# Attention, an expert layer pair and a range guard in one kernel: the query side on VectorE, merged cosine and sine products, whole rows kept between stages, one range pass less

### Which function is being tuned?

```python
def attn(q, k, v, a_re, a_im):                     # B=4, H=8, S=768, D=48
    mag = np.sqrt(a_re * a_re + a_im * a_im)
    scale = np.minimum(mag, 0.999) / (mag + 1e-06)
    a_re_n, a_im_n = (a_re * scale, a_im * scale)
    for t in range(S):
        ar, ai = (a_re_n[:, :, t, :, None], a_im_n[:, :, t, :, None])
        new_re = ar * S_re - ai * S_im
        new_im = ar * S_im + ai * S_re
        kv = np.einsum('bhd,bhe->bhde', k[:, :, t], v[:, :, t])
        S_re, S_im = (new_re + kv, new_im)
        y[:, :, t] = np.einsum('bhd,bhde->bhe', q[:, :, t], S_re)
    return y

def moe(x, w_in, w_out):                           # 3072 tokens, 384 -> 2048 -> 384
    h = x @ w_in
    return (h * np.cos(h)) @ w_out

def moe2(x, w_gate, w_output_gate, w1, w2):        # 8 experts, the best one for each token
    logits = x @ w_gate
    e_idx = np.argmax(logits, axis=1)
    ...
    out[mask] = gate_w[mask, None] * eom[mask, e, None] * (np.maximum(x[mask] @ w1[e], 0.0) @ w2[e])

moe2(moe(rows(attn(q, k, v, a_re, a_im))))         # rows: (B*S, H*D) = (3072, 384)
```

### What was edited?

It makes five edits. The query side moves from GpSimd to VectorE, behind the key side of the same tile. On both sides the product by the cosine and the product by the sine become one instruction of 128x768, which reads its first operand twice by a broadcast. The pass over `a_im` for its largest absolute value goes; the largest squared magnitude is taken instead by the instruction that adds the two squares. In the attention ScalarE copies a finished tile once, whole, to `x_raw` (which shares its place with `x_lo`); the split into `x_hi` and `x_lo` is made for three tiles at once, for the first group near the end of the attention (ScalarE and VectorE, 128x1152 each), for each later group within chunks 6 and 7 of the group before it. The branch for data out of range writes `x_raw` in place of the two parts.

```diff
@@ GpSimd: the block is removed
-        def q_side(n):
-            pool.wait_ge(exps, n + 1)
-            pool.wait_ge(qk_in[n % RING], ring_need(n, 32))
-            wait(pool, q_ready, n)
-            nc.gpsimd.tensor_tensor(qe[:, :], qs[:, n % RING, :], eq[:, n % 2, :], ALU.mult).then_inc(qchain, 1)
-            pool.wait_ge(trig, trig_need(n))
-            wait(pool, qT_ps, 2 * (n - 1))
-            pool.wait_ge(qchain, n + 1)
-            nc.gpsimd.tensor_tensor(qf[:, n % 2, :, 0, :], shape3(qe[:, :]), shape3(cos_of(n)), ALU.mult)
-            nc.gpsimd.tensor_tensor(qf[:, n % 2, :, 1, :], shape3(qe[:, :]), shape3(sin_of(n)),
-                                    ALU.mult).then_inc(q_ready, 1)
-        for n in range(NT):
-            q_side(n)
@@ both sides on VectorE
+    def turn_of(n):
+        return cs[n // G % 2][:, :, n % G, :].rearrange("p s (h d) -> p h s d", h=H)
+    def both(x):
+        return shape3(x)[:, :, None, :].to_broadcast([P, H, 2, D])
@@ def k_side(n):
-            nc.vector.tensor_tensor(kf[:, n % 2, :, 0, :], shape3(ke[:, :]), shape3(cos_of(n)), ALU.mult)
-            nc.vector.tensor_tensor(kf[:, n % 2, :, 1, :], shape3(ke[:, :]), shape3(sin_of(n)),
-                                    ALU.mult).then_inc(k_ready, 1)
+            nc.vector.tensor_tensor(kf[:, n % 2, :, :, :], both(ke[:, :]), turn_of(n), ALU.mult).then_inc(k_ready, 1)
+        def q_side(n):
+            dve.wait_ge(exps, n + 1)
+            dve.wait_ge(qk_in[n % RING], ring_need(n, 32))
+            wait(dve, q_ready, n)
+            nc.vector.tensor_tensor(qe[:, :], qs[:, n % RING, :], eq[:, n % 2, :], ALU.mult).then_inc(qchain, 1)
+            dve.wait_ge(trig, trig_need(n))
+            wait(dve, qT_ps, 2 * (n - 1))
+            dve.wait_ge(qchain, n + 1)
+            nc.vector.tensor_tensor(qf[:, n % 2, :, :, :], both(qe[:, :]), turn_of(n), ALU.mult).then_inc(q_ready, 1)
@@ the range passes
-        def range_im(j):
-            dve.wait_ge(a_in[j % 2], a_need(j))
-            nc.vector.tensor_reduce(ranges[:, 1, j:j + 1], ai[:, j % 3, :, :], AX.XY, ALU.max,
-                                    apply_absolute_value=True).then_inc(range_in, 1)
@@ def magnitude(j):
-            nc.vector.tensor_tensor(m, m, flat(sq_im[:, :, :]), ALU.add).then_inc(mag_sum, 1)
+            nc.vector.tensor_tensor_reduce(m, m, flat(sq_im[:, :, :]), 1.0, 0.0, ALU.add, ALU.max,
+                                           ranges[:, 1, j:j + 1]).then_inc(mag_sum, 1)
@@ ScalarE
-        def high_x(n):
+        def copy_x(n):
             act.wait_ge(y_done, n + 1)
-            nc.scalar.copy(x_hi[:, n, :, :].rearrange("p k t -> p (k t)"), bank[6 + n % 2][:, 0:M]).then_inc(x_hi_done, 1)
+            nc.scalar.copy(x_raw[:, n, :, :].rearrange("p k t -> p (k t)"),
+                           bank[6 + n % 2][:, 0:M]).then_inc(x_copied, 1)
+        def high_x(g):
+            nc.scalar.copy(rows_of_group(x_hi, g), rows_of_group(x_raw, g)).then_inc(xs_hi, 1)
@@ def group (ScalarE), chunk i
+                if not last and i == SPLIT_AT:
+                    high_x(g + 1)
@@ VectorE
-        def low_x(n):
-            dve.wait_ge(x_hi_done, n + 1)
-            nc.vector.tensor_tensor(x_lo[:, n, :, :].rearrange("p k t -> p (k t)"), bank[6 + n % 2][:, 0:M],
-                                    x_hi.bitcast(F32)[:, n, :, :].rearrange("p k t -> p (k t)"),
-                                    ALU.subtract).then_inc(x_copied, 1)
+        def low_x(g):
+            wait_apart(dve, dve_passed, (xs_hi, g + 1))
+            nc.vector.tensor_tensor(rows_of_group(x_lo, g), rows_of_group(x_raw, g),
+                                    rows_of_group(x_hi.bitcast(F32), g), ALU.subtract).then_inc(xs_split, 1)
@@ VectorE's step of the attention
             if n + 1 < NT:
                 k_side(n + 1)
-            if n >= 2:
-                low_x(n - 2)
-            if sizing:
-                range_im(j + 3)
+                q_side(n + 1)
@@
+            if n == NT - 3:
+                low_x(0)
@@ def group (VectorE), chunk i
+                if not last and i == SPLIT_AT + 1:
+                    low_x(g + 1)
@@ def group (TensorE), chunk i
                 elif not last:
+                    if ahead == FC:
+                        pe.wait_ge(xs_split, g + 2)
                     into(g * FC + ahead, g + 1, ahead - FC)
```

More of the change, by code:

```diff
@@ L30 @@
 TURN_DOWN = float(np.nextafter(np.float32(TURN), np.float32(0)))
-LEAST_RE, MOST_IM = 0.7, 1.0
+LEAST_RE, MOST_MAG = 0.7, 1.49
 LOG_CAP = float(np.log(np.float32(0.999)))
@@ L105, in build @@
     x_hi = place("x_hi", [P, NT, KC, P], F32R)
+    x_raw = place("x_raw", [P, NT, KC, P], offset=at[0])
     x_lo = place("x_lo", [P, NT, KC, P], F32R)
@@ L309, in build @@
     wo_split = sem("wo_split")
-    x_hi_done = sem("x_hi_done")
+    xs_hi = sem("xs_hi")
+    xs_split = sem("xs_split")
     fy_done = sem("fy_done")
@@ L441, in past @@
         return isinstance(s, int) and s + ahead >= NS
+    SPLIT_AT = 6
     ROWS_TURN, ROWS_SUM = (0, 5, 10), (3, 8, 13)
@@ L788, in copy_k, with rows_of_group @@
                            bank[1][0:2 * D, :].rearrange("p (h t) -> p h t", h=HH)).then_inc(kT_copied[hf], 1)
-        def high_x(n):
+        def copy_x(n):
             act.wait_ge(y_done, n + 1)
-            nc.scalar.copy(x_hi[:, n, :, :].rearrange("p k t -> p (k t)"), bank[6 + n % 2][:, 0:M]).then_inc(x_hi_done, 1)
+            nc.scalar.copy(x_raw[:, n, :, :].rearrange("p k t -> p (k t)"),
+                           bank[6 + n % 2][:, 0:M]).then_inc(x_copied, 1)
+        def rows_of_group(x, g):
+            first = g * G if isinstance(g, int) else bass.ds(g * G, G)
+            part = slice(first, first + G) if isinstance(g, int) else first
+            return x[:, part, :, :].rearrange("p g k t -> p (g k t)")
+        def high_x(g):
+            nc.scalar.copy(rows_of_group(x_hi, g), rows_of_group(x_raw, g)).then_inc(xs_hi, 1)
         def high_win(c):
@@ L867, in step @@
             if n > 0:
-                high_x(n - 1)
+                copy_x(n - 1)
             if n + AHEAD < NT:
@@ L875, in step @@
                 reciprocal_guess(j + 3)
+            if n == NT - 3:
+                act.wait_ge(x_copied, G)
+                high_x(0)
             if n >= NT - 2:
@@ L884, in _ @@
         high_wout(0)
-        high_x(NT - 1)
+        copy_x(NT - 1)
         def piece_size(b, n, g, i, t0):
@@ L1139, in guess_times @@
             dve.wait_ge(squares, 2 * j + 1)
-            dve.wait_ge(range_in, 2 * j + 1)
+            dve.wait_ge(range_in, j + 1)
             r = flat(ar[:, j % 2, :, :])
@@ L1152, in take_ratio @@
             dve.wait_ge(squares, 2 * j + 2)
-            dve.wait_ge(range_in, 2 * j + 2)
             x = flat(ai[:, j % 3, :, :])
@@ L1238, in _ @@
         guess_times(0)
-        range_im(0)
         invert(0)
@@ L1246, in _ @@
         guess_times(1)
-        range_im(1)
         invert(1)
@@ L1254, in _ @@
         k_side(0)
+        q_side(0)
         half_log(1)
@@ L1281, in step @@
                 if j == 0:
-                    range_im(2)
                     magnitude(2)
@@ L1301, in _ @@
             if n == NT - 6:
-                dve.wait_ge(range_in, 2 * NG)
+                dve.wait_ge(range_in, NG)
+                dve.wait_ge(mag_sum, NG)
                 nc.vector.tensor_reduce(range2[:, 0:1], ranges[:, 0, :], AX.X, ALU.min)
                 nc.vector.tensor_reduce(range2[:, 1:2], ranges[:, 1, :], AX.X, ALU.max).then_inc(range_in, 1)
-                dve.wait_ge(range_in, 2 * NG + 1)
+                dve.wait_ge(range_in, NG + 1)
                 nc.vector.tensor_scalar(range2[:, 0:1], range2[:, 0:1], LEAST_RE, None, ALU.is_lt)
-                nc.vector.tensor_scalar(range2[:, 1:2], range2[:, 1:2], MOST_IM, None,
+                nc.vector.tensor_scalar(range2[:, 1:2], range2[:, 1:2], MOST_MAG, None,
                                         ALU.is_gt).then_inc(rangec, 1)
@@ L1310, in _ @@
                 nc.vector.tensor_tensor(range2[:, 2:3], range2[:, 0:1], range2[:, 1:2], ALU.max).then_inc(rangec, 1)
-        low_x(NT - 2)
         low_wout(0)
@@ L1314, in _ @@
         nc.vector.tensor_copy(beyond[:, :], range2[:, 3:4]).then_inc(beyond_ready, 1)
-        low_x(NT - 1)
         def recur(b, n, g, i, t0):
@@ L1357, in recur @@
             nc.vector.memset(f1[:, 0, 0:1], 0.0).then_inc(fy_done, 1)
-            dve.wait_ge(fy_done, 2 * i + 1)
+            wait_apart(dve, dve_passed, (fy_done, i + 1))
             def piece_of(x):
                 return x[:, bass.ds(n, 1), :, bass.ds(g * TC, TC)].rearrange("p a k t -> p (a k) t")
[L1362 to L1365, removed]
+            nc.vector.tensor_copy(piece_of(x_raw), fy[:, :, :]).then_inc(fb_used, 1)
             wait_apart(dve, dve_passed, (fb_used, i + 2))
@@ L1372, in _ @@
         dve.wait_ge(x_copied, NT)
+        dve.wait_ge(beyond_ready, 1)
         with dve.If(dve.value_load(beyond[0:1, 0:1], min_val=0, max_val=1)):
@@ L1375, in _ @@
```

(5 more changed lines are left out.)

### What does the profiler show before the change?

The page is one execution under the profiler, slowest core; times in us unless marked ns, Lnnn a source line. Parts: engine busy times, 40 slices in busy tenths (PEclk is TensorE's granted clock), DMA queues, the critical chain, the costliest instruction groups (busy, mean ns, idle before and its releaser), DMA issues.

```text
span 1088.1 us, 21444 instructions
## 1 busy us (share of the span) xinstructions
PE 967.8 (89%) x6847; PEld 893.7 (82%) x6848; DVE 576.8 (53%) x969; ACT 556.9 (51%) x1029; POOL 357.1 (33%) x344
## 2 busy tenths in 40 slices
PE   0559889889779999999999999994599999999996
PEld 0247777778679999999999999983489988999985
DVE  4589999988665554545454555447122222222221
ACT  5567778766466666666666666651122222222221
POOL 0134434345116453635353535330111222211211
PEclk9889999999899999999999999995699999999998
DMA  9326655336247664646565555656787857771110
GB/s 179 53 45 105 110 97 103 53 67 176 46 140 247 209 231 151 217 162 207 169 200 185 184 193 176 199 173 197 236 254 248 271 180 252 251 249 39 38 37 2
DMA packets 209977, 172.18 MB, mean 158 GB/s; under 512 B 152583, under 2 KB 157762, under 8 KB 209536
## 3 DMA queue, kind: packets, MB, share of 16 engines
q1 hardware_dynamic: 202832, 160.01, 51.4%
q0 software_dynamic: 3968, 10.82, 3.1%
q10 hardware_dynamic: 3120, 0.59, 0.4%
HBM read 111.58 MB, written 61.18 MB: 159 GB/s over the span
## 4 chain that ended last, share of the span: by engine, by line
PE 75%; DVE 9%; issue 5%; DMA 5%; ACT 4%; DVEq 0%; SPq 0%; ACTq 0%; POOL 0%; POOLq 0%
PE bank L1562 19%; PE bank L1573 18%; PE bank L1670 12%; PE bank L1700 12%; DMA wexp<-expert_parts 3%; PE bank L1678 2%; PE bank L1528 2%; PE bank L1592 1%; PE bank L1481 1%; PE bank L1465 1%; PE bank L1488 1%; PE bank L1646 1%; DVE kT L1190 1%; DVE kf L1184 1%; DVE ranges L1129 1%
## 5 line engine op out<-in xcount | busy, mean ns | idle before, releaser
L1390 DVE SCALAR_TENSOR_TENSOR rr<-bank,rr 128x384 f32<-128x384 f32 x128 | 71.3, 557 | 141.0 <-ACT rr L916 141.0
L1562 PE MATMUL bank<-x_hi,win_lo 128*128 (+1 forms) x384 | 133.9, 349 | 5.3 <-DVE range L1376 5.3
L662 POOL CAST ew_hi<-ew_raw 128x512 fp32r<-128x512 f32 x96 | 62.1, 647 | 228.0 <-DMA ew_raw<-in_moe_w 227.9
L664 POOL TENSOR_TENSOR ew_lo<-ew_raw,ew_hi 128x512 fp32r<-128x512 f32 x96 | 129.6, 1350 | 15.4 <-issue 7.6
L1573 PE MATMUL bank<-wout_hi,g_lo 128*128 128x384 f32 x384 | 129.0, 336 | 2.0 <-DVE g_lo L1395 2.0
L1562 PE MATMUL bank<-x_hi,win_hi 128*128 (+1 forms) x384 | 130.2, 339 | 0.0
L1562 PE MATMUL bank<-x_lo,win_hi 128*128 (+1 forms) x384 | 129.9, 338 | 0.0
L1573 PE MATMUL bank<-wout_hi,g_hi 128*128 128x384 f32 x384 | 128.8, 335 | 0.0
L1573 PE MATMUL bank<-wout_lo,g_hi 128*128 128x384 f32 x384 | 128.4, 334 | 0.0
L981 ACT CAST hT_hi<-bank 128x512 fp32r<-128x512 f32 x62 | 33.4, 590 | 185.2 <-PE bank L1678 185.2
L1700 PE MATMUL bank<-wexp,hT_hi 128*128 x496 | 126.9, 337 | 0.0
(11 more groups left out here) (196 smaller groups left out, 2090.5 us busy)
## 6 DMA issues: line engine op xcount, KB each, us to landing
wexp<-expert_parts SPq DMA_DIRECT2D x96, 512.0 KB, 4.7
ew_raw<-in_moe_w SPq DMA_DIRECT2D x96, 256.0 KB, 3.0
expert_parts<-ew_hi SPq DMA_DIRECT2D x96, 256.0 KB, 2.0
expert_parts<-ew_lo SPq DMA_DIRECT2D x96, 256.0 KB, 2.4
ar<-in_a_re SPq DMA_DIRECT2D x24, 192.0 KB, 4.6
qs<-in_q SPq DMA_DIRECT2D x24, 192.0 KB, 2.9
ks<-in_k SPq DMA_DIRECT2D x24, 192.0 KB, 3.5
vs<-in_v SPq DMA_DIRECT2D x24, 192.0 KB, 2.9
```

Of the source, the lines that this page charges most:

```text
L662: nc.gpsimd.tensor_copy(ew_hi[:, i % PB, :], ew_raw[:, i % PB, :]).then_inc(piece_hi, 1)
L664: nc.gpsimd.tensor_tensor(ew_lo[:, i % PB, :], ew_raw[:, i % PB, :], ew_hi.bitcast(F32)[:, i % PB, :], ALU.subtract).then_inc(piece_split, 1)
L1390: nc.vector.scalar_tensor_tensor(out=r, in0=bank[f % HB][:, 0:GT], scalar=TURN, in1=r, op0=ALU.mult, op1=ALU.mult).then_inc(g_full, 1)
L1562: last = mm(bank[f % HB][:, 0:GT], w[:, kk, f * P:(f + 1) * P], x[:, bass.ds(g * G, G), kk, :], start=(m == 0), stop=(m == len(parts) - 1))
```

### How long did it take before?

| | |
|---|---|
| median of 3 | 1089.18 us (1087.47 to 1089.72) |
| the profiled execution | 1089.95 us, span 1088.1 us |
| busy in the span: PE, PEld | 967.8 us (89%), 893.7 us (82%) |
| DVE, ACT, POOL | 576.8 us (53%), 556.9 us (51%), 357.1 us (33%) |
| attention | about 0 to 303 us of the span |
| second stage | about 303 to 737 us |
| third stage, with the routing | about 737 to 1088 us |

### What was predicted before the run?

The prediction took VectorE to bound the attention until TensorE is full from 243 us. Savings of 15 us in the steps and 2.5 us at the head sum to 17.5 us, giving 1072 us, between 1063 and 1083.

### Faster or slower?

Run time went down by 1.1%.

| | before | after |
|---|---|---|
| median | 1088.86 us (1087.47 to 1089.72) | 1076.62 us (1075.52 to 1077.49) |
| the profiled execution | 1089.95 us, span 1088.1 us | 1077.06 us, span 1075.3 us |

The ratio is 0.9885, with a 95% interval from 0.9871 to 0.9900: the change makes the kernel 12.2 us faster. The prediction said 1072 us, between 1063 and 1083.

The account below looks back on a forecast made before the run.

Parts of the forecast that it names:

- the steps: Attention, in stretches of three steps: about 28 us in place of 31, 2.8 us saved 5.5 times, 15 us in all.
- the head: Before the first attention step: two or three range passes of 1.33 us go, with little beside them, saving 2.5 us.
- VectorE bounds the attention: Attention from 117 to 148 us: VectorE busy 29.24 of 31 us, TensorE 26.80; about five and a half such stretches follow.
- 2.8 us saved in each stretch: Three attention steps: VectorE's load falls about 3.0 us to 26.3, level with TensorE's 26.80, so about 28 us replaces 31.
- The move is free: Query side to VectorE in the attention: keys and queries together take 2.88 us, where keys alone took 2.89 beside GpSimd.
- GpSimd's work is what made VectorE's products slow: Attention key side: with GpSimd gone, scaling takes 0.55 us instead of 0.92, and a merged product 0.89 instead of 1.15 + 0.82.
- Nothing gained or lost behind the steps: From 243 us and in the second stage TensorE is full; grouped splits add about 1.3 us each to VectorE: no change.

### Why was the prediction right, and where two of its terms were off?

**The outcome.** The kernel became 12.2 us faster (1088.86 to 1076.62 us, ratio 0.9885, interval 0.9871 to 0.9900), inside the range of 1063 to 1083 us that was forecast around 1072 us. The main cause is work taken off VectorE in the attention, above all the range pass over the imaginary part. With only that pass removed from the kernel before, it took 1081.59 us beside 1089.62 us: 8.0 of the 12.2 us. With the pass put back into the changed kernel it took 1084.59 us, which gives back 8 us from the other side. Part of it reaches the time through TensorE: with shorter waits for VectorE its clock stays at full speed. The number 1072 came closer than its terms: the steps were put too high and the head too low, and that these misses partly cancel is luck.

**VectorE bounds the attention: right, for a shorter time than was said.** The prediction read three steps of 31 us with VectorE busy for 29.24 us, and counted five and a half such stretches. There were four between the head and 225 us. The fifth, 28.14 us long, is paced by TensorE (26.76 us busy, VectorE 22.55 us) and takes 28.14 us after the change too. The prediction had taken the first stretch in which TensorE is visibly full, from 243 us, as the end of VectorE's part; cut at the same instruction in each third step, the rows show the turn 18 us earlier.

**2.8 us saved in each stretch: too much, and it comes in another way.** The four took 123.64 us before and 114.64 us after, 2.25 us each. VectorE's own load fell by 2.6 us where 3.0 us were forecast. The short stretches gained only 1.4 us. TensorE is next in line there: it is busy for 26.3 of 28.06 us, and from 99.4 to 116.8 us it carries the chain of waits of the changed kernel, but for one copy of transposed keys. The long ones gained 3.1 us, more than VectorE's work fell. There TensorE had waited 2.17 us for VectorE's wrapped angles, and the clock fell behind the wait:

```profile
203.44 1.38 PE L1474 MATMUL bank<-logd,upto 128*128 128x384 f32 x2 [2.17 <-DVE ai L1171]
...
203.40:206.50 3.10, 3.06 (x12) 2.31 (x13) 1.88 (x4) 0.87 (x2) 0.69 (x1) 0.55 0.00 0
```

These are, of the kernel before, that product in TensorE's timeline, and the stretch behind it (length, busy PE, PEld, DVE, ACT and POOL, granted clock, DMA share, GB/s). Of full speed 0.55 was granted, so it was mostly at 1.2 GHz, and the product took 1.38 us. The page "TensorE: Matmul & The Clock Gate" of the Trainium skill (What's actually happening) says that the clock events of three measured kernels showed the two levels only, and that values between them had been inferred from durations; a mean of 0.55 over 3.1 us, taken as a mixture of the two levels, agrees with that. In the kernel after, the same product starts after a shorter wait:

```profile
190.73 0.88 PE L1493 MATMUL bank<-logd,upto 128*128 128x384 f32 x2 [1.20 <-DVE ai L1176]
```

The wait is 1.20 us, the clock stays at 1.00, and over a long stretch TensorE is busy for 25.94 in place of 27.60 us. So 1.7 of the 3.1 us are TensorE's clock, which the prediction did not have in its sum. A second case bears out that size: in the changed kernel with the range pass put back, two long stretches with the same work of VectorE (28.35 and 28.34 us) took 30.44 us at a clock of 1.00 and 32.09 us at 0.95. With only the range pass removed from the kernel before, TensorE's busy time in a long stretch fell to 25.94 us as well, so this part comes with the range pass.

**The head: 2.5 us forecast, 6.0 us measured.** This term was too small. Set beside each other, the chains of waits of the two kernels part in four places. The first two range passes make 2.44 us by the scaling of the first tile's keys (42.83 and 40.39 us), of which 0.2 us lie in the transfer of the inputs before them. The halving of the logarithm makes 0.74 us: it took 1.55 us while GpSimd made its products, and 0.76 us in the changed kernel. The key side of the second tile with the third range pass behind it took 5.07 us, and 2.98 us is what keys and queries take there together after the change, 2.09 us less. The other 0.71 us come between there and the first mask. The chain of the kernel before (start, us, what):

```profile
45.86 1.55 DVE logd L1161
...
59.44 1.28 DVE ke L1178
60.81 1.17 DVE kf L1183
61.98 1.27 DVE kf L1184
63.25 1.26 DVE ranges L1129
```

The halving in the chain of the kernel after:

```profile
43.46 0.76 DVE logd L1166
```

What the range pass is worth in the head depends on the rest: 2.4 us when it alone was removed from the kernel before, 4.1 us when it was put back into the changed one. The prediction knew the slow rate beside GpSimd and applied it to the steps, but not to the head. Its sum of 17.5 us stands beside 12.8 us in the spans because the steps were 6 us too high (15 and 9.0 us), the head 3.5 us too low, and 2.2 us that it had set to nothing were lost behind the steps.

**"The move is free": right.** The prediction estimated 1.44 us for a side on VectorE with GpSimd idle, and 2.88 us for both beside 2.89 us before. Measured were 0.55 + 0.96 = 1.51 us and 3.02 us. With the query side back on GpSimd and all else as changed the kernel took 1077.37 us, beside 1076.62 us.

**GpSimd's work is what made VectorE's products slow: right.** With idle GpSimd made to multiply constants, for which nobody waits, the kernel took 1097.45 us, 20.8 us more, and the four operations on a tile's keys and queries 4.17 in place of 3.02 us. The timeline of the kernel before shows the form that it takes:

```profile
155.80 1.92 POOL L646 TENSOR_TENSOR qf<-qe,cs_odd 128x384 f32<-128x384 f32 x1 [0.17 <-POOL qe L642]
...
156.77 1.37 DVE L1178 TENSOR_TENSOR ke<-ks,ek 128x384 f32<-128x384 f32 x1
...
157.69 1.33 POOL L647 TENSOR_TENSOR qf<-qe,cs_odd 128x384 f32<-128x384 f32 x1
...
158.28 1.16 DVE L1183 TENSOR_TENSOR kf<-ke,cs_odd 128x384 f32<-128x384 f32 x1
...
159.36 0.55 DVE L1184 TENSOR_TENSOR kf<-ke,cs_odd 128x384 f32<-128x384 f32 x1
```

The scaling of the keys starts inside GpSimd's product and ends at 158.14 us, 0.42 us after that product ends at 157.72 us; the cosine product ends at 159.44 us, 0.42 us after GpSimd's next one ends at 159.02 us. The sine product meets nothing and takes 0.55 us. So VectorE does not run at half rate, it waits for the end of GpSimd's instruction and then does nearly all its own work. The Trainium skill says the same in "SBUF — State Buffer", section Who interferes with whom: an operation of VectorE with two inputs in SBUF and one of GpSimd that reads SBUF take turns for whole instructions, while one with a single SBUF input is not held up, unless it is of a form that can take both of VectorE's ports, as `tensor_scalar` is. The rows agree on both. The one-input range pass over `ar` starts at 134.56 us, amid GpSimd's products (132.80 to 137.36 us), and takes 1.34 us, as it does in the kernel after. The halving of the logarithm, a `tensor_scalar`, took twice its time beside GpSimd in the head, as said above, and 0.75 us where GpSimd was idle.

**Nothing gained or lost behind the steps: nearly right.** From the last of those masks to the second stage the kernel after takes 0.5 us more, and in the second and third stage together 1.7 us more (786.9 and 785.2 us). Which part of the change costs this is open, and perhaps none does. In the second stage's products the grouped split does not show: the kernel with the split made tile by tile needs 428.4 us for them and the changed one 428.3 us. In the traces of eight kernels that all have the same matrix products there, the two stages take from 782.0 to 788.0 us.

**What each part is worth.** Taken out of the changed kernel one by one: the range pass 8 us; the whole rows 2.8 us by the medians (1079.38 us without them) and 1.4 us by the ratios to the kernel before, with 0.7 to 0.8 us in each stretch of the trace; the merging 0.6 us and the move of the query side 0.8 us by the medians, and for both nothing by the ratios, as both are less than the spread of the runs. Merging is worth more beside GpSimd than without it: a merged product took 1.55 us there and the two single ones 1.97 us, while with GpSimd idle it is 0.96 beside 1.11 us. Whether the merging and the move would each still be worth nothing if both were undone was not tried.

### What carries over to other kernels?

Cut the windows at the same instruction in each period before counting how often a saving repeats: two engines can hand the limit to each other well before either looks full in an equal slice. Before moving elementwise work from GpSimd to VectorE, compare VectorE's own rows beside GpSimd with those without it; here the move cost nothing because the waits that it ended paid for it. When TensorE waits for two microseconds in every period, price the clock behind the wait as well as the wait, and remember that the clock did not fall behind every such wait.

### What did the runs show of the hardware that was not expected?

- TensorE's granted clock fell behind one idle time of 2.47 us and not behind another of the same length in the same execution; the product behind it took 1.36 and 0.88 us. Behind the 1.20 us waits of the changed kernel, and behind waits of 1.67 us with the rows split tile by tile, it did not fall in the traces.
- Three products a tile on GpSimd for which nobody waits cost the kernel 20.8 us: 3.5 us of VectorE's time in three steps became 2.7 to 5.6 us, with TensorE's clock down to 0.86 in one stretch.
- A one-input `tensor_scalar` over 128x1152 on VectorE took 1.54 us beside GpSimd's products and 0.75 us without them, while a one-input reduction of that size took 1.34 us in both cases.
- An addition over 128x1152 that also takes the maximum into one column took 1.36 us on VectorE, as much as a plain product of that size, with a second instruction of 0.08 us to read the maximum; the separate pass that it replaces took 1.33 us.
